# A compact order table with its gate words laid above all other buffers, and g_lo directly behind g in the first dense group

## The chip, the core and the metric

The kernel runs on one core of a Trainium2 chip. The core has a matrix engine (TensorE, PE in the profile), a vector engine (VectorE, DVE), an activation engine (ScalarE, ACT), a general engine (GpSimd, POOL), and DMA queues of which SyncE (SP) issues most. The engines run their own instruction lists in order and meet at semaphores. The metric is the device time of one execution in microseconds. TensorE's clock is granted by the chip at one of two levels, 1.2 or 2.4 GHz; the profile shows it as a share of full speed.

## The reference

Three layers run one behind the other on 2304 tokens of 512 features.

```
x   = softmax(rope(q) rope(k)^T / 8) v            # 4 x 8 heads, 576 tokens, 64 features
e   = argmax(normalize(x) normalize(emb)^T / tau)  # 8 experts, one for each token
y   = gate * (relu(x w1[e]) w2[e])                 # 512 -> 1024 -> 512
h   = y w_in                                       # 512 -> 2048, all tokens
out = (h - tanh(h)) w_out                          # 2048 -> 512
```

All in float32. Products run as three products of halves: each operand is split into a high part (hi) and the rest (lo), and hi*hi, hi*lo and lo*hi are added up.

## The kernel before

The attention comes first, then `experts`, then `dense`; each is a block in which the five engines have a list each, ordered by hand.

In `experts` the tokens are handled in 25 tiles of 128 rows, sorted by expert. VectorE builds `entry`, three words for each token: where its row lies among the experts' rows, the token's number, and its gate. GpSimd scatters them into `order_dram` (18 indirect DMAs), so that row i of that table tells of the i-th token in dense order, without the gaps between experts. SyncE loads the table back as `order`. GpSimd uses word 0 to gather rows of y, word 1 to scatter the output, and ScalarE and VectorE multiply by word 2, the gate.

In `dense` the 18 tiles are taken in 9 groups of 256 tokens. A group has 8 steps; a step is one pair of 128-column slices of the hidden layer, so there are 72 steps. In a step:

- TensorE's `up` computes h for the pair into one of three PSUM buffers (line 1770);
- ScalarE's `read_h` takes abs, tanh, a square and a relu of h (lines 1851 to 1859), VectorE's `bend_h` makes the curve for small values and copies tanh over it for large ones (lines 2015, 2018, 2024), and `take_g` subtracts it from h: that is g (line 2033);
- ScalarE's `split_g` writes g_hi (line 1873 in group 0), VectorE's `split_lo` g_lo (line 2042);
- TensorE's `down` multiplies with w_out: with four plain products in group 0 (`down_plain`, line 1783), and with seven products of sums in the later groups (`down`, line 1806), for which GpSimd adds and subtracts blocks of g (lines 1974 to 1979).

Group 0 also prepares w_out. For each of the eight pairs, SyncE loads a block (wo_raw), ScalarE's `split_w` writes its high part (line 1880), VectorE's `split_w` its low part (line 2056), and GpSimd's `sum_w` makes four sums and differences (lines 1985 to 1990). VectorE's `split_w(m)` waits for both: the high part, and the sums that GpSimd reads from the same block. TensorE's `down_plain(m)` waits for g_lo and for the low part of w_out.

TensorE runs three `up` ahead of `down`. In the fourth and fifth step of each group the y rows of the next group are turned, and ScalarE and VectorE split them into y_hi (line 1841) and y_lo (line 2049); the first `up` of the next group waits for y_lo half by half. `gather(g)` on GpSimd (line 1954) fetches these rows.

The order of group 0 ahead of its loop is what the change touches, for example on VectorE:

```
split_w(0)
bend_h(0)
take_g(0)
split_w(1)
bend_h(1)
split_lo(0)
take_g(1)
```

SBUF addresses follow from the order of allocation in `build`, and in `dense` from `free_at`, the address behind `pos_i`. `spots` lays buffers out from a given address in steps of 32 bytes.

Of the kernel before, what the change touches and what calls it, by code (L numbers as in the profile page):

```python
# [15 lines left out]
P = 128  # L16
# [35 lines left out]
COLUMNS = 3  # L52
# [4 lines left out]
assert UP == RING  # L57

# [1117 lines left out]
def experts(nc, w1, w2, w_in, token, first_x, second_half, rows, x_dram, y_dram, order_dram, id_sb, stage, w_hi, w_lo, gid, plan, raw_l, norm,  # L1176
            gate, pos_i, start, tiles_of, counts, order, y_last):
# [9 lines left out]
    with ExitStack() as ctx:  # L1187
# [15 lines left out]
        entry = sb("entry", [P, T, COLUMNS], I32)  # L1203
        token_f = sb("token_f", [P, T])
        slot_f = sb("slot_f", [P, T])
        dense_pos = sb("dense_pos", [P, T], U32)
        gaps = sb("gaps", [P, E])
        beyond = sb("beyond", [P, T, E - 1])
# [32 lines left out]
        def _(sp):  # L1241
# [25 lines left out]
            sp.dma_start(order[:], order_dram.rearrange("(t p) c -> p t c", p=P)).then_inc(order_step, 16)  # L1267

        @block.gpsimd
        def _(pool):  # L1270
# [68 lines left out]
            pool.wait_ge(order_step, 32)  # L1339
# [172 lines left out]
        def _(dve):  # L1512
# [40 lines left out]
            def enter():  # L1553
# [12 lines left out]
                nc.vector.tensor_copy(entry[:, :, 2].bitcast(F32), gate[:]).then_inc(entry_done, 1)  # L1566
# [31 lines left out]
            for i in range(GT):  # L1598
                y = rows[:, FIRST_Y + i, :]
                nc.vector.tensor_scalar(y, y, order[:, i, 2:3].bitcast(F32), None, ALU.mult)  # L1600


GT = 2
# [27 lines left out]
def dense(nc, w_out, id_sb, y_dram, w_hi, w_lo, w_at, free_at, order, y_first, y_last, out):  # L1631
# [7 lines left out]
    with ExitStack() as ctx:  # L1639
# [189 lines left out]
        def _(act):  # L1829
            def gate_y(g):  # L1830

                act.wait_ge(*gathers_of(g))
                for i in range(GT):
                    t = g * GT + i
                    nc.scalar.activation(y_sb[:, i, :], y_sb[:, i, :], ACT.Copy,
                                         scale=order[:, t, 2:3].bitcast(F32)).then_inc(gated, 1)
# [79 lines left out]
            split_w(1)  # L1916
            read_h(1)
            split_g(0)
# [26 lines left out]
        def _(pool):  # L1945
# [46 lines left out]
            sum_w(0)  # L1992

            pool.wait_ge(y_last, 16)
            gather(1)
            for m in range(1, KP):
                sum_w(m)
            for step in range(KP, LAST_PAIR):
                g, m = pair_of(step)
                combine(step)  # L2000
                if m == 1:
                    scatter(g - 1)
                if m == 2 and g + 1 < GROUPS:
                    gather(g + 1)
# [4 lines left out]
        def _(dve):  # L2009
# [124 lines left out]
def build(nc, a, out):  # L2134
# [6 lines left out]
    with ExitStack() as ctx:  # L2141
# [12 lines left out]
        start, _ = sb("start", [P, 16])  # L2154
        tiles_of, _ = sb("tiles_of", [P, 16], I32)
        counts, _ = sb("counts", [P, E], I32)
# [4 lines left out]
        with ExitStack() as inner:  # L2161
# [6 lines left out]
                    w_hi, w_lo, gid, plan, raw_l, norm, gate, pos_i, start, tiles_of, counts, order, y_last)  # L2168
        dense(nc, a["w_out"], id_sb, y_dram, w_hi, w_lo, w_at, -(-free_at // 32) * 32, order, rows[:, FIRST_Y:FIRST_Y + GT, :],
# [56 lines left out]
```

## Time and profile before

| | us |
|---|---|
| median of 3 runs | 1053.87 |
| lowest, highest | 1052.34, 1054.19 |
| the profiled execution | 1054.03 |
| its span, first to last instruction | 1051.9 |

| engine | busy us | share of the span |
|---|---|---|
| TensorE, matmul | 987.9 | 94% |
| TensorE, weight load | 909.2 | 86% |
| VectorE | 671.8 | 64% |
| GpSimd | 673.4 | 64% |
| ScalarE | 584.2 | 56% |

Attention runs to about 350 us, the experts to 626, the dense layer from there to the end. Weight loads of TensorE lie beside its matmuls. A busy share is an average over these parts, and a timeline shows for each instruction how long its engine stood idle before it, and what ended that.

### The profile page before, as it was taken

Reading aid. Unit: us, or ns where it says so; the run is one execution under the profiler, and the core shown is the slowest. Engines: PE = TensorE matmul, PEld = TensorE weight load, DVE = VectorE, ACT = ScalarE, POOL = GpSimd, SP = SyncE. Lnnn points to the kernel's source line nnn. Section 1 sums busy time; section 2 is a strip of 40 time slices with the busy share of each in tenths; the row PEclk is TensorE's granted clock in tenths of the full one; section 3 lists DMA queues with packets and bytes.
Section 4 is the critical chain, followed back from the end, with each engine's and each line's share of the span. In section 5 each row is a group of like instructions: output and inputs, shape, how many; then the busy total and the mean of one; then the engine's idle time right before and its main releaser. Section 6 shows DMA issues by size and latency. Waiting matters only on the chain. (4 is left out here: it accounts for less than half of the span.)

```text
span 1051.9 us, 20561 instructions
## 1 busy us (share of the span) xinstructions
PE 987.9 (94%) x6840; PEld 909.2 (86%) x6841; DVE 671.8 (64%) x1132; ACT 584.2 (56%) x1145; POOL 673.4 (64%) x551
## 2 busy tenths in 40 slices
PE   3999999999999799999999988999999999999994
PEld 2889999899898678888888867899999999999994
DVE  5667777777776772111111118989887888888784
ACT  2667777777776642222222226867656566565652
POOL 1998878878820049649989609355656756566463
PEclk9999999999999799999999998999999999999999
DMA  8767656566752365414432213010100101011000
GB/s 250 192 192 197 177 153 178 172 164 166 236 160 49 127 222 189 161 61 139 140 103 84 61 69 142 1 41 2 41 11 31 41 2 41 2 41 37 5 21 20
DMA packets 58953, 108.39 MB, mean 103 GB/s; under 512 B 21120, under 2 KB 26752, under 8 KB 56576
## 3 DMA queue, kind: packets, MB, share of 16 engines
q1 hardware_dynamic: 50080, 85.24, 27.9%
q0 software_dynamic: 5456, 16.02, 4.6%
q10 hardware_dynamic: 3344, 6.13, 1.7%
q8 instruction: 48, 0.79, 0.3%
q14 instruction: 25, 0.20, 0.1%
HBM read 61.93 MB, written 17.06 MB: 75 GB/s over the span
## 5 line engine op out<-in xcount | busy, mean ns | idle before, releaser
L1770 PE MATMUL hd_ps<-y_hi,w_hi 128*128 128x256 f32 x576 | 163.1, 283 | 1.6 <-DVE y_lo L2049 1.4
L1770 PE MATMUL hd_ps<-y_lo,w_hi 128*128 128x256 f32 x576 | 163.0, 283 | 0.0
L1770 PE MATMUL hd_ps<-y_hi,w_lo 128*128 128x256 f32 x576 | 162.2, 282 | 0.0
L1974 POOL TENSOR_TENSOR g_raw<-g_raw 128x128 f32<-128x128 f32 x64 | 68.0, 1062 | 142.3 <-DVE g_raw L2033 142.0
L1806 PE MATMUL m_ps<-wo_hi,g_hi 128*128 128x256 f32 x448 | 128.4, 287 | 6.0 <-DVE g_lo L2042 5.2
L1039 DVE TENSOR_REDUCE neg_max<-ps 128x1 f32<-128x576 f32 x144 | 108.1, 751 | 30.4 <-PE ps L585 27.9
L1055 DVE TENSOR_TENSOR pt_lo<-ps,pt_hi 128x512 fp32r<-128x512 f32 x144 | 99.3, 689 | 43.0 <-ACT pt_hi L802 41.2
L1806 PE MATMUL m_ps<-wo_lo,g_hi 128*128 128x256 f32 x448 | 126.6, 283 | 0.0
L1806 PE MATMUL m_ps<-wo_hi,g_lo 128*128 128x256 f32 x448 | 126.2, 282 | 0.0
L802 ACT ACTIVATE pt_hi<-ps 128x512 fp32r<-128x512 f32 x144 | 86.9, 603 | 59.7 <-PE ps L632 58.4
L1875 ACT ACTIVATE g_hi<-g_raw 128x896 fp32r<-128x896 f32 x64 | 61.0, 952 | 96.4 <-POOL g_raw L1979 96.4
L1770 PEld LDWEIGHTS hd_ps<-y_hi,w_hi 128*128 128x128 f32 x576 | 109.6, 190 | 2.6 <-DVE y_lo L2049 1.8
L1770 PEld LDWEIGHTS hd_ps<-y_lo,w_hi 128*128 128x128 f32 x576 | 109.5, 190 | 0.4
L1770 PEld LDWEIGHTS hd_ps<-y_hi,w_lo 128*128 128x128 f32 x576 | 109.8, 191 | 0.0
L781 ACT ACTIVATE probs<-ps,neg_max 128x576 f32<-128x576 f32 x128 | 95.5, 746 | 16.3 <-DVE neg_max L1039 16.0
L585 PE MATMUL ps<-k_st,q_st 128*128 128x288 f32 x512 | 95.5, 312 | 6.4 <-DMA q_st<-qk_split 4.5
L632 PE MATMUL ps<-id_sb,probs 128*128 128x128 f32 x576 | 87.9, 279 | 5.9 <-DVE pt_lo L1055 5.5
L1806 PEld LDWEIGHTS m_ps<-wo_hi,g_hi 128*128 128x128 f32 x448 | 84.4, 188 | 9.4 <-DVE g_lo L2042 8.5
L1522 DVE TENSOR_TENSOR h_lo<-ht_ps,h_hi 128x512 fp32r<-128x512 f32 x40 | 25.8, 686 | 101.8 <-ACT h_hi L1480 101.8
L656 PE MATMUL ps<-pt_hi,v_split 128*128 128x256 f32 (+1 forms) x320 | 86.1, 350 | 2.4 <-DVE pt_hi L1055 0.8
L585 PEld LDWEIGHTS ps<-k_st,q_st 128*128 128x128 f32 x512 | 77.6, 200 | 8.7 <-issue 4.0
L1806 PEld LDWEIGHTS m_ps<-wo_lo,g_hi 128*128 128x128 f32 x448 | 84.5, 189 | 0.0
(277 smaller groups left out, 2745.6 us busy)
## 6 DMA issues: line engine op xcount, KB each, us to landing
k_st<-qk_split SPq DMA_DIRECT2D x64, 288.0 KB, 4.5
raw_qk<-in_qk SPq DMA_DIRECT2D x14, 1152.0 KB, 5.1
w_stage<-in_w SPq DMA_DIRECT2D x28, 512.0 KB, 3.7
q_st<-qk_split SPq DMA_DIRECT2D x60, 144.0 KB, 3.3
y_rows<-y_row ACTq DMA_DIRECT2D x20, 256.0 KB, 2.3
raw_v<-in_v SPq DMA_DIRECT2D x32, 128.0 KB, 2.2
w_stage<-in_w_in SPq DMA_DIRECT2D x8, 512.0 KB, 3.9
wo_raw<-in_w_out SPq DMA_DIRECT2D x8, 512.0 KB, 7.2
```

What stands on the lines that cost most here:

```text
L585: last = nc.tensor.matmul(dst[:, a:z], q_st[r][u][:, at:at + P], keys[r][u][:, key:key + z - a], start=h == 0, stop=h == 1)
L632: last = nc.tensor.transpose(dst[:, j * P:(j + 1) * P], probs[r][:, j, key:key + P], id_sb[:])
L656: nc.tensor.matmul(ps[:, CUT - MAIN // 2 - P + a:CUT - MAIN // 2 - P + z], main, pt_hi[:, k, a:z], start=begin, stop=False)
L781: nc.scalar.activation(dst, score[(r + i) % 2], ACT.Exp, bias=neg_max[r][:, i:i + 1], accum_out=row_sum[r][:, i:i + 1]).then_inc(exp_done, 1)
L802: op = nc.scalar.activation(pt_hi[:, FULL if name == "M" else int(name[1]), P:P + MAIN], src, ACT.Identity)
L1039: nc.vector.tensor_reduce(neg_max[r][:, i:i + 1], score[(r + i) % 2], AX.X, ALU.max, negate=True).then_inc(max_done, 1)
L1055: nc.vector.tensor_tensor(lo_at, src, hi_at.bitcast(F32), ALU.subtract).then_inc(lo_done, 1)
L1522: nc.vector.tensor_tensor(h_lo[:, cols, :], ht_ps[f][:], h_hi[:, cols, :].bitcast(F32), ALU.subtract).then_inc(h_split, 1)
L1770: op = nc.tensor.matmul(hd_ps[step % DEPTH][:, k * G:(k + 1) * G], w[:, c, cols], y[r][:, c % 2, :], start=c == 0 and k == 0 and h == 0, s ...
L1806: op = nc.tensor.matmul(m_ps[:, bank, side, :], rows, cols[:, w, :], start=m == 0 and side == 0 and h == 0, stop=m == KP - 1 and h == 2, s ...
L1875: nc.scalar.activation(g_hi[r][:], g_raw[r][:, 1:8, :], ACT.Identity).then_inc(ghi_done, 1)
L1974: nc.gpsimd.tensor_tensor(g[:, S1, :], g[:, G21, :], g[:, G22, :], ALU.add).then_inc(sum_step, 1)
```

## The change

There are three pieces.

**The table.** An entry has four words, the gate twice. SyncE loads words 0 and 1 as `order` and words 2 and 3 as `row_gate`, with a DMA each; GpSimd's first gather by `order` waits for one more DMA. The multiplications read `row_gate`.

**The places.** `pos_i`, `gate`, `start`, `tiles_of`, `counts` and the scratch of `entry` go to fixed addresses from 221184 on, `row_gate` to 229216, above all other buffers. `spare` keeps 32 bytes open. `free_at` falls by 32 bytes, and what lies behind the tables in attention and experts by 384. In `dense` the three one-word constants go behind g_raw, which brings g_raw and g_lo down by 128 bytes.

**The order in dense's group 0.** ScalarE splits g(0) before it reads h(1); VectorE makes g_lo(0) directly behind g(0), and does the low part of w_out's pair 1 behind g(1); GpSimd waits for y_last ahead of its first sum, and gathers group 1's rows behind the sums of pair 1.

```diff
-COLUMNS = 3
+COLUMNS = 4
+HIGH = 221184
+TOP = 229216
...
+            table = order_dram.rearrange("(t p) c -> p t c", p=P)
+            sp.dma_start(order[:], table[:, :, 0:2]).then_inc(order_step, 16)
+            sp.dma_start(row_gate[:], table[:, :, 2:4]).then_inc(order_step, 16)
...
-            pool.wait_ge(order_step, 32)
+            pool.wait_ge(order_step, 48)
...
-                nc.vector.tensor_copy(entry[:, :, 2].bitcast(F32), gate[:]).then_inc(entry_done, 1)
+                nc.vector.tensor_copy(entry[:, :, 2:4].bitcast(F32), gate[:].unsqueeze(2).to_broadcast([P, T, 2])).then_inc(entry_done, 1)
...
-        bend_bias = put("bend_bias", [P, 1])
-        end_bias = put("end_bias", [P, 1])
-        pause = put("pause", [P, 1])
+        g_at = free_at + PAIR + 4 * (2 * DC * G + 8 * G + 14 * P)
         g_raw = [put(f"g_raw{r}", [P, 8, P]) for r in range(2)]
-        g_at = free_at + PAIR + 4 * (2 * DC * G + 8 * G + 14 * P) + 96
...
+        smalls = put("smalls_d", [P, 8])
+        bend_bias, end_bias, pause = (smalls[:, i:i + 1] for i in range(3))
...
             split_w(1)
+            split_g(0)
             read_h(1)
-            split_g(0)
...
-            sum_w(0)
-
             pool.wait_ge(y_last, 16)
-            gather(1)
-            for m in range(1, KP):
+            for m in range(KP):
                 sum_w(m)
+                if m == 1:
+                    gather(1)
...
             take_g(0)
+            split_lo(0)
+            bend_h(1)
+            take_g(1)
             split_w(1)
-            bend_h(1)
-            split_lo(0)
-            take_g(1)
...
-        order, _ = sb("order", [P, T, COLUMNS], I32)
-        pos_i, free_at = sb("pos_i", [P, T], U32)
-        gate, _ = sb("gate", [P, T])
-        gid, _ = sb("gid", [P, MT], U32)
...
+        order, _ = sb("order", [P, T, 2], I32)
+        sb("spare", [P, 8])
+        gid, free_at = sb("gid", [P, MT], U32)
+        put = spots(nc, HIGH)
+        pos_i = put("pos_i", [P, T], U32)
+        gate = put("gate", [P, T])
...
+        row_gate = nc.alloc_sbuf_tensor_at("row_gate", [P, T, 2], I32, offset=TOP)
```

VectorE, at the start of dense, before the change. A name's number tells buffers apart: wo_lo_10783 belongs to pair 0 of w_out, wo_lo_10784 to pair 1; g_raw_10823 is g(0), g_raw_10824 g(1).

```order
L2056 TENSOR_TENSOR wo_lo_10783<-wo_raw_10791,wo_hi_10775 128x1024
L2015 SCALAR_TENSOR_TENSOR curve_10816<-curve_10816 128x512
L2018 SCALAR_TENSOR_TENSOR curve_10816<-curve_10816,hd_ps 128x512
L2023 MEMSET pause 128x1
L2024 COPY_PREDICATED curve_10816<-mag,tanh 128x512
L2033 TENSOR_TENSOR g_raw_10823<-hd_ps,curve_10816 128x512
L2056 TENSOR_TENSOR wo_lo_10784<-wo_raw_10792,wo_hi_10776 128x1024
L2015 SCALAR_TENSOR_TENSOR curve_10817<-curve_10817 128x512
L2018 SCALAR_TENSOR_TENSOR curve_10817<-curve_10817,hd_ps 128x512
L2023 MEMSET pause 128x1
L2024 COPY_PREDICATED curve_10817<-mag,tanh 128x512
L2042 TENSOR_TENSOR g_lo_10825<-g_raw_10823,g_hi_10818 128x512
L2033 TENSOR_TENSOR g_raw_10824<-hd_ps,curve_10817 128x512
```

The same place in the changed kernel, where wo_lo_10796 is pair 0 and wo_lo_10797 pair 1.

```order
L2059 TENSOR_TENSOR wo_lo_10796<-wo_raw_10804,wo_hi_10788 128x1024
L2018 SCALAR_TENSOR_TENSOR curve_10829<-curve_10829 128x512
L2021 SCALAR_TENSOR_TENSOR curve_10829<-curve_10829,hd_ps 128x512
L2026 MEMSET smalls_d 128x1
L2027 COPY_PREDICATED curve_10829<-mag,tanh 128x512
L2036 TENSOR_TENSOR g_raw_10833<-hd_ps,curve_10829 128x512
L2045 TENSOR_TENSOR g_lo_10835<-g_raw_10833,g_hi_10831 128x512
L2018 SCALAR_TENSOR_TENSOR curve_10830<-curve_10830 128x512
L2021 SCALAR_TENSOR_TENSOR curve_10830<-curve_10830,hd_ps 128x512
L2026 MEMSET smalls_d 128x1
L2027 COPY_PREDICATED curve_10830<-mag,tanh 128x512
L2036 TENSOR_TENSOR g_raw_10834<-hd_ps,curve_10830 128x512
L2059 TENSOR_TENSOR wo_lo_10797<-wo_raw_10805,wo_hi_10789 128x1024
```

g_lo of step 0 has moved up five rows, and the low part of w_out's pair 1 is behind g of step 1. Both lists are the same from the next row on.

GpSimd, at the start of dense, before the change: the sums of pair 0 end in t_raw_10799.

```order
L1990 TENSOR_TENSOR t_raw_10799<-wo_raw_10791 128x256
L1954 DMA y_sb<-y_rows,order 128x512 x2
L1985 TENSOR_TENSOR wo_raw_10792<-wo_raw_10792 128x256
L1987 TENSOR_TENSOR wo_raw_10792<-wo_raw_10792 128x256
L1989 TENSOR_TENSOR wo_raw_10792<-wo_raw_10792 128x256
L1990 TENSOR_TENSOR t_raw_10800<-wo_raw_10792 128x256
```

The same place in the changed kernel.

```order
L1994 TENSOR_TENSOR t_raw_10812<-wo_raw_10804 128x256
L1989 TENSOR_TENSOR wo_raw_10805<-wo_raw_10805 128x256
L1991 TENSOR_TENSOR wo_raw_10805<-wo_raw_10805 128x256
L1993 TENSOR_TENSOR wo_raw_10805<-wo_raw_10805 128x256
L1994 TENSOR_TENSOR t_raw_10813<-wo_raw_10805 128x256
L1958 DMA y_sb<-y_rows,order 128x512 x2
```

The gather has moved behind the four sums of pair 1.

## Rows read from the trace of the kernel before

**Rows 1.** Busy time by stretch, columns: stretch, length, engines, clock, DMA.
```profile
100.00:300.00 200.00, 194.18 (x1492) 182.17 (x1491) 149.02 (x270) 146.37 (x351) 163.49 (x71) 1.00 0.65 186
646.20:652.10 5.90, 5.88 (x15) 4.71 (x16) 5.61 (x7) 4.72 (x9) 5.67 (x7) 0.50 0.00 0
652.10:667.00 14.90, 14.90 (x103) 13.72 (x102) 14.56 (x19) 10.68 (x19) 14.43 (x13) 1.00 0.01 1
677.00:978.00 301.00, 299.79 (x2467) 295.62 (x2467) 254.69 (x394) 195.14 (x317) 181.41 (x240) 1.00 0.08 26
```

**Rows 2.** Timeline of TensorE: start, us, line, tiles, [idle before <- releaser].
```profile
639.02 0.38 PE L1770 MATMUL hd_ps<-y_hi,w_hi 128*128 128x256 f32 x1 [0.19 <-DVE g_raw L2033]
646.22 0.79 PE L1783 MATMUL m_ps<-wo_hi,g_hi 128*128 128x512 f32 x1 [4.10 <-DVE g_lo L2042]
...
677.15 0.39 PE L1770 MATMUL hd_ps<-y_hi,w_hi 128*128 128x256 f32 x1 [0.43 <-DVE y_lo L2049]
```

**Rows 3.** Chain of waits, 560 to 680 us: start, us, what.
```profile
676.39 0.71 DVE y_lo L2049
```

**Rows 4.** Timeline of VectorE, first dense group.
```profile
634.12 1.29 DVE L2056 TENSOR_TENSOR wo_lo<-wo_raw,wo_hi 128x1024 fp32r<-128x1024 f32 x1 [4.81 <-POOL t_raw L1990]
635.34 0.68 DVE L2015 SCALAR_TENSOR_TENSOR curve<-curve 128x512 f32<-128x512 f32 x1
...
636.87 1.36 DVE L2024 COPY_PREDICATED curve<-mag,tanh 128x512 f32<-128x512 uint32 x1
638.27 0.69 DVE L2033 TENSOR_TENSOR g_raw<-hd_ps,curve 128x512 f32<-128x512 f32 x1
640.41 1.68 DVE L2056 TENSOR_TENSOR wo_lo<-wo_raw,wo_hi 128x1024 fp32r<-128x1024 f32 x1 [1.45 <-POOL t_raw L1990]
642.01 1.21 DVE L2015 SCALAR_TENSOR_TENSOR curve<-curve 128x512 f32<-128x512 f32 x1
643.25 0.69 DVE L2018 SCALAR_TENSOR_TENSOR curve<-curve,hd_ps 128x512 f32<-128x512 f32 x1
...
644.07 1.00 DVE L2024 COPY_PREDICATED curve<-mag,tanh 128x512 f32<-128x512 uint32 x1
644.97 1.20 DVE L2042 TENSOR_TENSOR g_lo<-g_raw,g_hi 128x512 fp32r<-128x512 f32 x1
646.09 0.68 DVE L2033 TENSOR_TENSOR g_raw<-hd_ps,curve 128x512 f32<-128x512 f32 x1
646.89 1.23 DVE L2015 SCALAR_TENSOR_TENSOR curve<-curve 128x512 f32<-128x512 f32 x1
```

**Rows 5.** Timeline of GpSimd, and landing of its first gather.
```profile
633.27 0.74 POOL L1990 TENSOR_TENSOR t_raw<-wo_raw 128x256 f32<-128x256 f32 x1
...
635.42 1.41 POOL L1954 DMA_INDIRECT y_sb<-y_rows,order  x1 [0.30 <-issue]
...
DMA to landing us min/median/max: 6.4/6.6/6.7
```

**Rows 6.** Timeline of ScalarE, first dense group.
```profile
638.33 0.60 ACT L1851 ACTIVATE mag<-hd_ps 128x512 f32<-128x512 f32 x1 [1.88 <-DVE curve L2024]
...
639.30 0.73 ACT L1858 ACTIVATE curve<-mag,bend_bias 128x512 f32<-128x512 f32 x1
...
640.53 0.62 ACT L1873 ACTIVATE g_hi<-g_raw 128x512 fp32r<-128x512 f32 x1
```

**Rows 7.** Timeline of VectorE once GpSimd's sums are over.
```profile
674.02 0.77 DVE L2024 COPY_PREDICATED curve<-mag,tanh 128x512 f32<-128x512 uint32 x1
```

**Rows 8.** Line 1880 of ScalarE: duration ns min/median/max, first and last start.
```profile
L1880 ACT ACTIVATE wo_hi<-wo_raw x8: 1043/1048/1061, 631.0 to 678.3; 128x1024 fp32r<-128x1024 f32 x8
```

**Rows 9.** Line 1267's load of the order: landing; GpSimd's last weight split.
```profile
DMA to landing us min/median/max: 6.1/6.1/6.1
...
592.04 2.41 POOL L1290 TENSOR_TENSOR w_lo<-w_stage,w_hi 128x1024 fp32r<-128x1024 f32 x1
...
577.54 0.43 SPq L1267 DMA_DIRECT2D order<-order_rows  x1
```

More of the change, by code:

```diff
@@ L1176, in experts @@
 def experts(nc, w1, w2, w_in, token, first_x, second_half, rows, x_dram, y_dram, order_dram, id_sb, stage, w_hi, w_lo, gid, plan, raw_l, norm,
-            gate, pos_i, start, tiles_of, counts, order, y_last):
+            gate, pos_i, start, tiles_of, counts, order, row_gate, high_at, y_last):
     with ExitStack() as ctx:
@@ L1202, in experts @@
         y_row = sb("y_row", [P, D])
[L1203 to L1208, printed above, removed]
+        put = spots(nc, high_at)
+        entry = put("entry", [P, T, COLUMNS], I32)
+        token_f = put("token_f", [P, T])
+        slot_f = put("slot_f", [P, T])
+        dense_pos = put("dense_pos", [P, T], U32)
+        gaps = put("gaps", [P, E])
+        beyond = put("beyond", [P, T, E - 1])
         xt_ps = ctx.enter_context(nc.psum_tensor("xt_ps", [P, DC, P], F32))
@@ L1266, in _ @@
             sp.wait_ge(rows_moved, 16 * T)
-            sp.dma_start(order[:], order_dram.rearrange("(t p) c -> p t c", p=P)).then_inc(order_step, 16)
+            table = order_dram.rearrange("(t p) c -> p t c", p=P)
+            sp.dma_start(order[:], table[:, :, 0:2]).then_inc(order_step, 16)
+            sp.dma_start(row_gate[:], table[:, :, 2:4]).then_inc(order_step, 16)
         @block.gpsimd
@@ L1599, in _ @@
                 y = rows[:, FIRST_Y + i, :]
-                nc.vector.tensor_scalar(y, y, order[:, i, 2:3].bitcast(F32), None, ALU.mult)
+                nc.vector.tensor_scalar(y, y, row_gate[:, i, 0:1].bitcast(F32), None, ALU.mult)
 GT = 2
@@ L1628, with dense @@
 BANK_FREE = (1, 3, 6, 7)
-def dense(nc, w_out, id_sb, y_dram, w_hi, w_lo, w_at, free_at, order, y_first, y_last, out):
+def dense(nc, w_out, id_sb, y_dram, w_hi, w_lo, w_at, free_at, order, row_gate, y_first, y_last, out):
     with ExitStack() as ctx:
@@ L1835, in gate_y @@
                     nc.scalar.activation(y_sb[:, i, :], y_sb[:, i, :], ACT.Copy,
-                                         scale=order[:, t, 2:3].bitcast(F32)).then_inc(gated, 1)
+                                         scale=row_gate[:, t, 0:1].bitcast(F32)).then_inc(gated, 1)
             def split_y(g, half):
@@ L2149, in build @@
         id_sb, _ = sb("id_sb", [P, P])
-        order, _ = sb("order", [P, T, COLUMNS], I32)
-        pos_i, free_at = sb("pos_i", [P, T], U32)
-        gate, _ = sb("gate", [P, T])
-        gid, _ = sb("gid", [P, MT], U32)
-        start, _ = sb("start", [P, 16])
-        tiles_of, _ = sb("tiles_of", [P, 16], I32)
-        counts, _ = sb("counts", [P, E], I32)
+        order, _ = sb("order", [P, T, 2], I32)
[4 more added lines that the diff above has]
+        gate = put("gate", [P, T])
+        start = put("start", [P, 16])
+        tiles_of = put("tiles_of", [P, 16], I32)
+        counts = put("counts", [P, E], I32)
+        high_at = HIGH + 4 * (24 + 24 + 16 + 16 + E)
+        row_gate = nc.alloc_sbuf_tensor_at("row_gate", [P, T, 2], I32, offset=TOP)
         plan, _ = sb("plan", [P, ROWS, MT], I32)
@@ L2167, in build @@
             experts(nc, a["w1"], a["w2"], a["w_in"], a["token_id"], first_x, second_half, rows, x_dram, y_dram, order_dram, id_sb, stage,
-                    w_hi, w_lo, gid, plan, raw_l, norm, gate, pos_i, start, tiles_of, counts, order, y_last)
-        dense(nc, a["w_out"], id_sb, y_dram, w_hi, w_lo, w_at, -(-free_at // 32) * 32, order, rows[:, FIRST_Y:FIRST_Y + GT, :],
+                    w_hi, w_lo, gid, plan, raw_l, norm, gate, pos_i, start, tiles_of, counts, order, row_gate, high_at, y_last)
+        dense(nc, a["w_out"], id_sb, y_dram, w_hi, w_lo, w_at, -(-free_at // 32) * 32, order, row_gate, rows[:, FIRST_Y:FIRST_Y + GT, :],
               y_last, out)
```

## The prediction

> **What bounds the kernel now.** I read the busy time by stretch first, then TensorE's stalls, then the chain of waits, then the other engines' timelines around the longest stall. The reader is to see in the stretches that TensorE is busy 97% of the attention (194.18 of 200 us) and 99.6% of the dense part behind its first group (299.79 of 301) [rows 1]. Only shorter TensorE work or shorter TensorE stalls can move such a stretch. The changed code in the program's order sits in the first dense group, where TensorE has two stalls: 4.10 us before the first plain product of group 0 (line 1783), released by VectorE's g_lo, and 0.43 us before the second half of the first product of group 1, released by VectorE's y_lo [rows 2]. After the 4.10 us the granted clock is 0.50 for 5.9 us, TensorE's level of 1.2 GHz instead of 2.4 [rows 1]. It looks as if 4.10 us plus half of 6.8 us of slow clock (the row's 5.9 us are part of it), some 7.5 us, lay there to be had.
>
> But the chain of waits says otherwise: it runs through VectorE up to y_lo at 676.39 [rows 3] and only then, at 677.15, joins TensorE [rows 2]. In 652.1 to 667 VectorE is busy 14.56 of 14.90 us [rows 1]. So in this group VectorE's queue sets when TensorE may enter group 1, and TensorE had by then worked off its debt, all but nothing: it came to that point at 676.7 and waited 0.43. **The question for the order is how much earlier or later VectorE gets to y_lo.**
>
> **The change part by part.** I write (0), (1) for the pair of 128-column slices of the hidden layer that an instruction works on.
>
> *The order of VectorE, ScalarE and GpSimd in group 0.* From the first split of w_out, at 634.12, to the end of g_raw(0), at 638.96, VectorE now runs wo_lo(0) 1.29, curve 0.68, curve with PSUM, copy 1.36, g_raw 0.69 [rows 4]. GpSimd issues a gather beside the first two [rows 5], and they are at their short durations; beside GpSimd's sums the same operations take 1.68 (wo_lo) and 1.21 to 1.23 (curve), while the one that reads PSUM stays at 0.69, and a copy takes 1.00 against 0.77 once GpSimd is quiet [rows 4, 7]. The change puts the four sums of pair 1 where the gather is and the gather behind them. So wo_lo(0) grows by about 0.4 and curve by 0.5, and the copy, at 1.36 the dearest of its kind, goes to about 1.0: 0.4 + 0.5 - 0.4 = **+0.5 us**. Bounds: no contention at all (-0.4, the copy alone gains) to all of it with no gain on the copy (+1.0).
>
> From the end of g_raw(0) to the curve of (2), at 646.89, it takes 7.93 us now: 1.45 of waiting (wo_lo(1) needs the last sum of pair 1, which releases it), wo_lo(1) 1.6, curve 1.2, curve with PSUM 0.72, pause and copy 1.0, g_lo(0) 1.1, g_raw(1) 0.8 [rows 4]. Afterwards: VectorE waits for ScalarE's g_hi(0), 0.62 [rows 6] and two handovers, 0.7; meanwhile ScalarE could not start on h(1), since the split of g now stands ahead of it in its queue. Now it starts abs(1) at 638.33, before g_raw(0) is done, and has the square at 640.03, 1.70 later [rows 6]; in the new order it starts at about 0.6 behind g_raw(0), so the square is there at 2.3. VectorE does g_lo(0) in 0.7 (1.2 if a sum is beside it, which the same wait would cover) and waits until 2.35. Then curve 1.24, curve 0.72, copy 1.1, g_raw 0.7, wo_lo(1) 1.7: 2.35 + 5.46 = 7.8. That is **-0.1 us**. A wait of 1.45 goes and waits of 0.7 and 0.95 come. Bounds: -0.7 (curve(1) finds no sum beside it) to +0.3 (the copy stays at 1.36).
>
> Everything VectorE does from there to y_lo is the same list, and GpSimd's sums, whose next pair starts after the gather in both orders, go on beside it. Sum: +0.4 us on the queue that releases TensorE.
>
> *What TensorE makes of it.* Its 4.10 us stall goes: g_lo(0) is done at about 641, while product 3 runs until about 642. But g_raw(1) is only 1 us earlier than now, and g_lo(1), which now comes behind wo_lo(1) and the next bend, no earlier: TensorE runs dry again before the second plain product, for 2.5 to 3 us (g_raw(1) at 645.6 lets product 4 run to 648.4; g_lo(1) ends near 651), and in pieces of 1 to 2 us up to y_lo. What it saves early it waits later; at y_lo it leaves when VectorE lets it. The 0.43 us of slack is the only part in which TensorE itself was late, and it is on the wrong side to give anything.
>
> *GpSimd's gather and its wait for y_last.* The gather goes some 3.5 us later; its rows land 6.4 to 6.7 us after issue [rows 5], so at about 648, and ScalarE first reads them in the third step of the loop, behind the product that VectorE's queue puts near 657; no one waits. y_last is waited for ahead of the first sum, but ScalarE waits for it too ahead of its first split, which began at 631.0 [rows 8]; GpSimd's first four sums ended at 634.0 [rows 5]. It costs nothing. If y_last were late, both would have been held already.
>
> *Order table.* Four words a row instead of three: the 18 scatters stay 18. The load, 2304 pieces of 12 bytes that landed 6.1 us after issue at 577.54 [rows 9], becomes two loads of 8 byte pieces. Side by side they land near 584, one behind the other near 590. What needs them is GpSimd's gather behind its last weight split, which ends at 594.45 [rows 9]. Cost 0; uncovered it would be 6.1 less 10.8 of slack. The wider copy of the gate (36 words instead of 18) stands in the expert part, where TensorE is the busy engine: 0, or 0.02 on an operation of 0.2.
>
> *Addresses.* The buffers of the attention and the experts behind the tables move down by 384 bytes, those of dense by 32, g by 128. ScalarE's split of w_out writes eight buffers at eight different places, one of them at an odd multiple of 32 bytes, and takes 1043 to 1061 ns [rows 8]: place is worth under 2% there, and the stretches where the moves are largest are TensorE's [rows 1]. I take 0, with 1 us either way as bounds, of 10 ns on about 100 such instructions in a row.
>
> The profiled execution took 1054.03 us, 2.1 more than its span and 0.16 over the median of 1053.87. With +0.4: 1054.4 on its own time, **1054.3** on the median. With both bounds of the order (-1.1 to +1.3) and of the addresses the forecast's own range is 1052 to 1056.
>
> The Trainium skill ("SBUF — State Buffer", section "Who interferes with whom") says that a VectorE instruction with two inputs in SBUF and a GpSimd instruction that reads SBUF share a port pair as an exclusive lock, the later one waiting for the whole of the other. The rows show 0.55 us of delay against GpSimd sums of 0.73, so a sum is in part over when VectorE asks. By the rule at its worst the two moved contentions would cost 1.5 us instead of 0.9, and the time would be 1054.9.
>
> **Rivals.**
> (a) *The stall and the slow clock are given back*, fully or half. TensorE's stall is the longest since the attention and its slow clock follows at once. If VectorE's queue had air before y_lo, up to 4.10 + 3.4 = 7.5 us would come: 1046.4; half would be 1050. Against it: 14.56 of 14.90 busy, and the chain. To gain over 2.1 us VectorE would have to shed four contentions of 0.55 that it meets now.
> (b) *The slow clock moves to a worse place.* Today it falls right behind the long stall, when TensorE has 30 us to make up for it. In the new order TensorE has several stalls of 1 to 3 us, the last ones around 669 to 671 (waiting for y_lo's first half). If the clock falls after one of those, it lies over the entry into group 1, where TensorE is the bound from then on: 3.4 us of slow clock cost 1.7, 6.8 cost 3.4. With +0.4 that is 1056.0 to 1057.7. It decides as soon as the slow stretch reaches beyond 677. For it: half clock was granted behind this kernel's 4.10 us stall; against it: the 0.43 us stall at 677 is followed by 1.00 [rows 1], and the early stalls, which are the long ones, have the whole group behind them to be made up in.
> The Trainium skill ("TensorE: Matmul & The Clock Gate", section "What's actually happening") has the full clock as something recent activity earns and idling loses. By it alone, fewer idle microseconds at a time would mean no slow clock at all, which here gives nothing as VectorE is the bound.
> (c) *Place matters after all*, by more than the row shows: 2.5 us either way, 1051.4 or 1056.4. Nothing in the profile speaks for it.
> (d) *The order does nothing of what it says*: the first product still waits for wo_lo or ScalarE. Same time within 0.2%.
>
> **Chances.** The forecast 0.60, (a) 0.12, (b) 0.14, (c) 0.10, (d) 0.04. A measurement of this kernel tells a change from none at about 0.2%, 2.1 us. Faster: (a), half of (c), and 0.01 of tails: 0.18. Slower: (b), half of (c), and 0.03 of more contention than bounded: 0.22. Same: 0.60. The range 1051.0 to 1057.0 leaves out most of (a) and the far end of (b).
>
> **What would show it.** Right: TensorE's stall before line 1783's first product is gone, a stall of 2 to 3 us stands before its second, y_lo(1,1) ends at 677 to 678, wo_lo(0) takes 1.6 or more, ScalarE's abs(1) starts behind g_hi(0). In the stretch behind that, TensorE's start in group 1 to the end is as long as before. Wrong: VectorE's last y_lo of group 0 before 675.5 (then contention or waiting was sized wrongly), granted clock below 1 after 677, or stretches before 626 that differ by over 0.5 us.

## The result, and the profile after

The changed kernel takes 1046.3 us (median of 6 runs, 1045.17 to 1048.62), the kernel before 1053.59 in the same comparison (6 runs, 1052.34 to 1055.43). The ratio is 0.9933 with a 95% interval of 0.9918 to 0.9948: 0.7% faster. The prediction said 1054.3, no change, with a range of 1051.0 to 1057.0. It was wrong, and on the side that it held least likely.

The profiled execution of the changed kernel took 1047.67 us, with a span of 1045.2 against 1051.9. I compare the starts of the same ScalarE instructions in both traces:

| stretch, by the times of before | before us | after us | difference |
|---|---|---|---|
| start to 363.7, attention | 363.74 | 362.64 | -1.10 |
| to 392.4, start of the experts | 28.64 | 26.58 | -2.06 |
| to 592.3, experts | 199.93 | 197.60 | -2.33 |
| to 625.1, last expert tiles | 32.83 | 33.12 | +0.29 |
| to 669.4, dense group 0 | 44.27 | 44.72 | +0.45 |
| to 1030.2, dense groups 1 to 8 | 360.79 | 356.69 | -4.10 |
| to the end | 21.71 | 23.86 | +2.15 |

The group on which the prediction spent its working came out near the forecast, +0.45 where +0.4 was said; the part on the prediction shows that this was in the main chance. The time came from two long stretches in which, by the busy shares, nothing could be had: TensorE is busy nearly all the time there, before and after. These are the windows of the changed kernel; the columns are those of [rows 1], whose first and fourth row the first and the fourth of these answer to. The second is the place of the old slow clock, the third the stretch that ends 4.8 us earlier than the one of [rows 1].

```profile
100.00:300.00 200.00, 194.14 (x1495) 182.43 (x1494) 148.99 (x272) 146.34 (x351) 163.33 (x70) 1.00 0.66 187
646.20:652.10 5.90, 5.68 (x36) 5.07 (x36) 5.73 (x8) 4.20 (x8) 5.67 (x6) 1.00 0.01 3
647.30:662.20 14.90, 14.09 (x87) 12.26 (x86) 14.56 (x19) 10.70 (x19) 14.43 (x13) 1.00 0.00 1
677.00:978.00 301.00, 298.79 (x2509) 294.92 (x2509) 257.18 (x398) 197.59 (x321) 183.14 (x244) 1.00 0.08 26
1020.00:1045.00 25.00, 12.45 (x70) 11.75 (x69) 9.88 (x17) 4.96 (x8) 7.46 (x10) 0.72 0.05 21
```

The row to look at is 677 to 978. TensorE is busy 298.79 us instead of 299.79, and yet it runs 2509 products instead of 2467. The share of busy time says that the engine is full. It does not say how fast it goes while it is full: the busy columns come from modelled ends, and products overlap. What one product costs is read from the distance of its start to the next one's. Of the last stretch, 1020 to 1045, the granted clock of 0.72 is the point: this execution lost part of its gain at the end, where before had 1.00.

TensorE's timeline in the experts, blocks of 24 products into h_ps: the second and the last product of a block stand here, 22 products apart. First the kernel before:

```profile
454.63 0.40 PE L1362 MATMUL h_ps<-w_lo,x_hi 128*128 x1
...
459.76 0.40 PE L1362 MATMUL h_ps<-w_hi,x_lo 128*128 x1
```

The changed kernel:

```profile
450.99 0.40 PE L1367 MATMUL h_ps<-w_lo,x_hi 128*128 x1
...
456.03 0.40 PE L1367 MATMUL h_ps<-w_hi,x_lo 128*128 x1
```

5.13 us against 5.04 for 22 products: 233.3 against 229.4 ns each, by starts in nanoseconds. The duration column is 0.40 in both and shows nothing of it. A tile has 48 such products (24 here and 24 of the second layer, into y_ps), and tile follows tile every 12.52 us before and 12.35 after; 16 tiles lie between 392 and 592, which by these rows would be 2.7 us; 2.33 were measured.

The same in the dense layer, blocks of 21 products of `down`, 20 products apart, pair 0 to 6. Before:

```profile
812.06 0.29 PE L1806 MATMUL m_ps<-wo_hi,g_hi 128*128 128x256 f32 x1
...
814.45 0.28 PE L1806 MATMUL m_ps<-wo_hi,g_lo 128*128 128x256 f32 x1
```

Changed kernel, a block of pair 0 to 6, then one of pair 7:

```profile
805.86 0.28 PE L1810 MATMUL m_ps<-wo_hi,g_hi 128*128 128x256 f32 x1
...
808.13 0.28 PE L1810 MATMUL m_ps<-wo_hi,g_lo 128*128 128x256 f32 x1
...
816.26 0.28 PE L1810 MATMUL m_ps<-wo_hi,g_hi 128*128 128x256 f32 x1
...
818.66 0.28 PE L1810 MATMUL m_ps<-wo_hi,g_lo 128*128 128x256 f32 x1
```

2.39 us before; 2.27 in the first block of the changed kernel, 113.4 ns a product; and 2.40, 120.0 ns, in pair 7 of the same kernel. Pair 7 of w_out is the only one that lies among the buffers that moved, so it moved together with g_hi and its distance from it is what it was (g_lo came 96 bytes nearer). These rows suggest what the experiments below then test: **the time of a product depends on how far apart its two operands lie in SBUF.** The 2.27 us are the best blocks, not the mean: of the 53 whole blocks of pairs 0 to 6 in groups 1 to 8, 21 run at 113 ns in the changed kernel and none before; the means are 115.5 and 119.0 ns.

From TensorE's first product of group 1 to the last `up` product, 351.86 us became 347.87. Sorted by kind, `up` behind `up` gave 1.87 of it (1471 spacings), `down` behind `down` 3.49 (1233), changes between kinds 0.66, and spacings above 0.33 us, the stalls, took back 2.03. What TensorE waits for from 677 us on, before and then after:

```profile
PE m_ps L1806 <- DVE g_lo L2042: 5.2, 4, 1.9
```

```profile
PE m_ps L1810 <- DVE g_lo L2045: 5.4, 7, 1.9
```

(us in total, times, the longest.) Most of both, with the longest of 1.9 us, stands behind the last `up` product. Up to there these waits are 0.4 us in one piece before and 1.7 us in five after, and the spacings above 0.33 us are 9 before and 12 after: with faster products VectorE's g_lo is last more often.

### The profile page after: what moved, and what is told of

It reads as the page before. It is cut to its first block and busy times, and to the rows that moved or that the text cites. A ratio compares the mean times of both kernels' runs of the same rounds, so it can differ in the third digit from the quotient of the medians.

```text
span 1045.2 us, 20563 instructions
## 1 busy us (share of the span) xinstructions
PE 977.8 (94%) x6840; PEld 902.5 (86%) x6841; DVE 672.1 (64%) x1132; ACT 584.0 (56%) x1145; POOL 676.4 (65%) x551
## 5 line engine op out<-in xcount | busy, mean ns | idle before, releaser
L1810 PEld LDWEIGHTS m_ps<-wo_hi,g_lo 128*128 128x128 f32 x448 | 86.0, 192 | 0.0
```

The source lines that it names most:

```text
L1810: op = nc.tensor.matmul(m_ps[:, bank, side, :], rows, cols[:, w, :], start=m == 0 and side == 0 and h == 0, stop=m == KP - 1 and h == 2, s ...
```

## The experiments

**Theory P (places).** The moved buffers make TensorE's products shorter. **Theory O (order).** The stall of 4.10 us and the slow clock behind it were worth their time after all, or the new order shifts what the later groups meet. Later, **theory R (relative)**: what counts is the distance between the stationary and the moving operand, by its remainder from dividing by 512 bytes, not where either lies. All slices of the operands begin at multiples of 512 bytes within their buffers, so one remainder stands for a whole kind of product. In what follows a distance is the address of x, h, y or g less that of its weights (w1, w2, w_in, w_out), as this remainder. In the experts and in `down` these weights are the moving operand and x, h or g the stationary one; in `up` it is the other way round. Dense's buffers count from `free_at`, the address at which `pos_i` begins (in the changed kernel `gid`). Spacings are means over all neighbouring products of a kind in a trace.

### The new places with the old order

Against the changed kernel; ScalarE stands here, VectorE and GpSimd go back likewise.

```diff
-            split_g(0)
             read_h(1)
+            split_g(0)
```

> The changed kernel with the three lists of dense's group 0 in their old order: table and places are changed, the order is not. Theory P (the places of the buffers shorten TensorE's spacing from matmul to matmul, the order of group 0 costs 0.4 us): about 1045.9 us, 0.7% faster than before; spacing behind w_lo,x_hi in the experts about 227 ns as in the changed kernel (233 before); TensorE's 4.1 us stall ahead of the first plain product is there again. Theory O (the order gives the 7 us): same as before, 1053.6, within 0.2%.

Measured: 1046.45 us, ratio to before 0.9944 (0.9931 to 0.9956). TensorE's timeline has the stall again:

```profile
642.34 0.79 PE L1787 MATMUL m_ps<-wo_hi,g_hi 128*128 128x512 f32 x1 [4.11 <-DVE g_lo L2046]
```

The whole gain is there with the old order and the old stall: O falls. That it is the places and not the table, which this kernel has in its new form too, is shown further down, where the gain goes with the table unchanged.

### The new order with the old places

Against the kernel before; ScalarE stands here, VectorE and GpSimd change likewise.

```diff
+            split_g(0)
             read_h(1)
-            split_g(0)
```

> The kernel before with the three lists in the new order and nothing else. Theory P: 1054.0 us (before +0.4), within 0.2% of before, spacing 233 ns as before. Theory O: 1046.3, 0.7% faster.

Measured: 1052.1 us, ratio 1.0005 (0.9995 to 1.0014). The order alone is worth nothing. This kernel also shows which rows of the table above are no effect of the change: its trace is 1.39 us ahead of before at 60 us, where nothing is edited, and 3.08 us shorter from 363.7 to 392.4, with all its spacings as before. Half clock lay over the start of the experts in some executions and not in others (granted clock 0.69 from 360 to 380 us before, 0.87 after). So of the -6.70 in the span about -6.0 belongs to the change (-2.33 + 0.45 - 4.10), and the rest, with the 2.15 lost at the end, is what executions of one kernel differ by. Even of the +0.45 most is of this kind, as said below.

### Dense 32 bytes up in the kernel before

```diff
-        dense(nc, a["w_out"], id_sb, y_dram, w_hi, w_lo, w_at, -(-free_at // 32) * 32, order,
+        dense(nc, a["w_out"], id_sb, y_dram, w_hi, w_lo, w_at, -(-free_at // 32) * 32 + 32, order,
```

and the three constants behind g_raw, as in the changed kernel. All large buffers of dense then begin at multiples of 64 bytes.

> The kernel before with dense's own buffers 32 bytes higher (so that they lie at multiples of 64, as after the change) and the one-word constants behind g, which brings g 64 bytes down. Experts and attention untouched. Theory P with the multiple of 64 as what counts in dense: the spacing in hd_ps and m_ps falls by 1 to 2 ns, 1728 and 1344 matmuls, 2 to 4 us: 1050 to 1051.5. If what counts is another property of the address, or not the address at all: 1053.6.

Measured: 1054.99 us, ratio 1.0029 (1.0018 to 1.0041): slower, which neither side expected. The question was whether alignment makes the difference. A multiple of 64 alone brings nothing; distances of y and g went from 224 to 256, and every product of `up` and `down` went to 120.0 ns, the slowest value seen:

```profile
810.32 0.28 PE L1805 MATMUL m_ps<-wo_hi,g_hi 128*128 128x256 f32 x1
...
812.72 0.28 PE L1805 MATMUL m_ps<-wo_hi,g_lo 128*128 128x256 f32 x1
```

### The experts' buffers back at their old places

```diff
+        sb("pad", [P, 96])
         plan, _ = sb("plan", [P, ROWS, MT], I32)
```

Attention and experts are then where they were before, dense keeps the new places.

> The changed kernel with 384 bytes of padding ahead of the tables, so that the buffers of attention and experts lie where they lay before; dense's places, table and order as changed. Theory P: the experts' spacing is back at 233 ns and 2 to 4 us are lost: 1048.5 to 1050. If the places of the experts' buffers don't count: 1046.3.

Measured: 1048.18 us, ratio 0.9963 (0.9950 to 0.9976). The experts are back at 233.3 ns a product and at 200.39 us from 392 to 592; `down` stays at 115.6, groups 1 to 8 at 356.23 us. By the traces the experts' places gave 2 to 3 us and dense's places, at some 4 us, the larger rest. The table and the order are those of the changed kernel, so the table did not give the experts' part.

### Four distances

Four kernels, one profiled execution each; edits against the changed kernel. Experts at 256, dense at 160:

```diff
+        sb("pad", [P, 16])
         plan, _ = sb("plan", [P, ROWS, MT], I32)
-        dense(nc, a["w_out"], id_sb, y_dram, w_hi, w_lo, w_at, -(-free_at // 32) * 32, order,
+        dense(nc, a["w_out"], id_sb, y_dram, w_hi, w_lo, w_at, -(-free_at // 32) * 32 - 32, order,
```

> The changed kernel with 64 bytes of padding ahead of the tables (experts' buffers 64 higher) and dense's buffers 32 lower. Theory R (what counts is the distance of TensorE's stationary operand from its moving one, modulo 512 bytes; seen so far in the experts: 64 slow, 192 fast; in dense: 0, 224 and 256 slow to middling, 192 fast): experts' x_hi lies 256 from w_hi, so about 233 ns as at 256 in dense; dense at 160, next to 192: 115.5 to 117.5 ns. Theory A (only the absolute address counts, a multiple of 64 or not): experts as in the changed kernel, 227 ns, since both addresses are multiples of 64; dense slower than 117, since its buffers are back at odd multiples of 32.

1050.48 us. The experts have the shortest products so far; this is its block of h_ps, 4.99 us for 22 products:

```profile
451.71 0.40 PE L1367 MATMUL h_ps<-w_lo,x_hi 128*128 x1
...
456.70 0.40 PE L1367 MATMUL h_ps<-w_hi,x_lo 128*128 x1
```

But `down` is at 119.8, and the gain in dense is gone, with table and order as changed. Both guesses of theory R missed here: it took 256 for slow in the experts and 160 for nearly as fast as 192 in dense. The other theory, absolute places, foresaw the slow dense but not the faster experts. So this kernel alone decides nothing between them; it gives two more points. Experts and dense at 320:

```diff
-        sb("spare", [P, 8])
-        gid, free_at = sb("gid", [P, MT], U32)
+        row_gate, free_at = sb("row_gate", [P, T, 2], I32)
+        free_at = 183232
...
+        gid = spots(nc, HIGH + 2048)("gid", [P, MT], U32)
+        sb("pad", [P, 32])
```

> The changed kernel with experts' buffers 128 higher and dense's 128 higher (row_gate stands behind order, gid high up). Theory R: both distances are 320 modulo 512. If the slow distances have a period of 128, this is as fast as 192 (227 to 231 ns, 115.5 ns); if the period is 256 or 512, 320 is slow like 64 (233 ns, 119 to 120).

1051.04 us: the experts at 233.3 as with 64, `down` at 115.9 and groups 1 to 8 at 357.99 us, nearly as with 192. Neither of the two answers expected for 320 fits both parts: it is slow in the experts and fast in dense. Experts at 448:

```diff
+        sb("pad", [P, 64])
         plan, _ = sb("plan", [P, ROWS, MT], I32)
```

> The changed kernel with experts' buffers 256 higher, dense untouched. Distance 448 modulo 512. Period of 256: as fast as 192, 227 to 231 ns. Period of 512: unknown, between 226 and 234.

1046.73 us, all spacings of the experts as with 192. And a change of the absolute places, with the weights of all layers 32 bytes higher: dense's y and g lie where the changed kernel has them, but at distance 160; x and h moved with the weights:

```diff
+        sb("base_pad", [P, 8])
         w_hi, w_at = sb("w_hi", [P, 2, CHUNKS * CHUNK], F32R)
...
-        dense(nc, a["w_out"], id_sb, y_dram, w_hi, w_lo, w_at, -(-free_at // 32) * 32, order,
+        dense(nc, a["w_out"], id_sb, y_dram, w_hi, w_lo, w_at, -(-free_at // 32) * 32 - 32, order,
```

> The changed kernel with everything up to the experts' buffers 32 bytes higher, both operands alike, and dense's own buffers at the addresses of the changed kernel while the weights w_hi, w_lo and wo are 32 higher. Theory R: experts' distance stays 192, so 227 to 231 ns as changed; dense's distance is 160, as in s1, so the same spacing as s1. Theory A: the experts' spacing changes, and dense's stays that of the changed kernel (115.5 in g, 115 to 116.6 in y).

1052.07 us. Its blocks, h_ps in the experts and then `down`, pair 5:

```profile
451.75 0.40 PE L1367 MATMUL h_ps<-w_lo,x_hi 128*128 x1
...
456.80 0.40 PE L1367 MATMUL h_ps<-w_hi,x_lo 128*128 x1
...
807.85 0.28 PE L1810 MATMUL m_ps<-wo_hi,g_hi 128*128 128x256 f32 x1
...
810.25 0.28 PE L1810 MATMUL m_ps<-wo_hi,g_lo 128*128 128x256 f32 x1
```

5.05 us for 22 products, as in the changed kernel (5.04), and 2.40 for 20, against its 2.27. The experts, moved as a whole, are as in the changed kernel (227.6, 229.7, 231.1 ns by kind). Dense, with y and g unmoved, is as in the first of these four kernels, whose distance it shares: 117.7 and 119.8 ns here, 117.8 and 119.8 there. That is theory R against a rule of absolute places, in both directions. Over all kernels, those of the next part included:

| distance | experts, 512 columns: ns, and us from 392 to 592 | `up`, 256 columns: ns | `down`, pairs 0 to 6: ns | groups 1 to 8: us |
|---|---|---|---|---|
| 0 | | 119.3 (third y buffer) | 119.6 (pair 7) | |
| 64 | 233.3; 199.9 to 200.7 | | | |
| 160 | | 117.8 | 119.8 | 361.8, 362.0 |
| 192 | 229.4; 197.5 to 198.0 | 115.9 | 115.4 to 115.9; 116.6 to 116.7 with all three y buffers at 192 | 356.2 to 357.3 |
| 224 (before) | | 118.2 | 119.0 | 360.7, 360.8 |
| 256 | 227.1, in one kernel 228.5; 195.6 to 196.9 | 120.0 | 120.0 | 363.0 |
| 320 | 233.3; 199.9 | 116.5 | 115.9 | 358.0 |
| 448 | 229.4; 197.5 | | | |

(The experts of before lie at 64, of the changed kernel at 192. In before, g_lo lies at 320, g_hi at 224; the mean is over both.) In the experts 64 equals 320 and 192 equals 448: what counts there repeats every 256 bytes. In dense 0 and 256 are alike too. The best remainder is not the same for both shapes: of those tried 256 is the best for 512 columns and the worst for 256 columns.

The starts show what a mean hides. Spacings in ns of one block of h_ps, worked out from the starts:

```
before, 64    236 231 236 230 236 231 236 231 236 230 236 231 236 231 236 ...
changed, 192  236 232 232 226 229 231 226 229 232 226 229 232 226 229 231 ...
at 256        232 231 227 227 226 227 227 226 227 227 226 227 227 226 227 ...
```

(The line at 256 is of the first of the four kernels.) Behind a short run-in the products lock into a rhythm of two or three spacings, or nearly one, to the end of the block. A mean of 229.4 is a mixture of 226, 229 and 232.

### Better than the changed kernel

Theory R says what else to move. Experts at 256 with dense left alone:

```diff
+        sb("pad", [P, 16])
         plan, _ = sb("plan", [P, ROWS, MT], I32)
```

> The changed kernel with a pad of 64 bytes in front of plan: in attention and experts all buffers behind the tables lie 64 bytes higher, so that x and h lie at a multiple of 256 bytes from the weights (remainder 256 of 512) instead of 192. Dense is untouched. Theory R (the spacing of TensorE's products depends on the distance between its two operands): h_ps with w_hi, x_hi goes from 231.2 to 226.8 ns, with w_hi, x_lo from 229.7 to 227.4, dense stays at 115.0 to 116.6; the experts take about 1.2 us less than in the changed kernel, ratio to the kernel before about 0.992. Rival (the one run at this distance was an accident, or belonged to dense's other places): spacing and time as in the changed kernel, ratio 0.993 to 0.994.

Measured: 1043.92 us (1042.49 to 1046.57), before beside it 1053.24, ratio 0.9912 (0.9896 to 0.9929). The 392 to 592 stretch takes 196.85 us, 0.75 less than in the changed kernel. But the spacing is 229.8 ns for w_hi, x_hi where 226.8 was expected: at the start of a block 9 or 10 spacings go like 229, 233, 236, 224, 231, 236, 228, 233, 231 before they lock at 227. The same buffers at the same places, in the first kernel at 256 and in the two below, lock after 2 to 5. Why this one doesn't is open. The interval overlaps that of the changed kernel (0.9918 to 0.9948), which was measured at another time: by this row alone the step from the changed kernel is not shown in the time, only the 0.75 us in the experts.

The third y buffer at 192:

```diff
-        y_hi = [(put_y if r == 2 else put)(f"y_hi{r}", [P, 2, G], F32R) for r in range(3)]
-        y_lo = [(put_y if r == 2 else put)(f"y_lo{r}", [P, 2, G], F32R) for r in range(3)]
-        mag = put("mag", [P, 2 * G])
-        tanh = put("tanh", [P, 2 * G])
+        y_hi = [put(f"y_hi{r}", [P, 2, G], F32R) for r in range(3)]
+        y_lo = [put(f"y_lo{r}", [P, 2, G], F32R) for r in range(3)]
+        mag = put_y("mag", [P, 2 * G])
+        tanh = put_y("tanh", [P, 2 * G])
```

> The changed kernel with four buffers of dense exchanged: y_hi2 and y_lo2, the third buffer of the ring, lie beside the other two at remainder 192 from the weights instead of 0, and mag and tanh, which TensorE never reads, take their place. Theory R: the third of the up products that read this buffer goes from 119.3 ns to 115.0 to 116.6, as the other two thirds: 576 products by 3.4 ns is 2.0 us less, time 1044.3, ratio 0.991 to 0.992. Rival (the third buffer is slow because of its region or its turn in the ring): 119.3 ns stays and the time stays at 1046.3. Second rival (mag and tanh at the low address slow ScalarE or VectorE): up faster, but the first group longer by up to 1 us.

Measured: 1047.42 us, ratio 0.9944 (0.9929 to 0.9958): no gain on the changed kernel's 0.9933. Here y_hi2 and y_lo2 are the only operands of TensorE that moved, and the spacing came as theory R has it: the third buffer's products fell from 119.3 to 115.5 ns, and `up` behind `up` from 172.69 to 170.36 us. The time did not follow. `down` behind `down` rose from 149.35 to 150.73 us, with its buffers untouched: 12 of its 53 blocks run at 113 ns instead of 21. That this is so because other products precede them is my reading. The changes between kinds took 0.51 us more and the spacings above 0.33 us 0.19 more; TensorE waits for VectorE's g_lo more often:

```profile
PE m_ps L1810 <- DVE g_lo L2045: 7.3, 11, 1.9
```

Of 2.3 us saved in `up` 0.25 arrive at the last `up` product.

Both edits together:

```diff
+        sb("pad", [P, 16])
...
+        y_hi = [put(f"y_hi{r}", [P, 2, G], F32R) for r in range(3)]
+        mag = put_y("mag", [P, 2 * G])
```

> Both edits: the 64 bytes in front of plan, and the third y buffer at remainder 192. Theory R: the gains add up, 1.2 + 2.0 us below the changed kernel: 1043.1, ratio about 0.990. Rival: one of the two gives nothing, then 1044 to 1045, or neither, then 1046.3.

Measured: 1043.74 us, ratio 0.9908 (0.9894 to 0.9922). The experts are at 227.1 throughout, 196.24 us. The ratio cannot be told from that of the first edit, and is not the sum of two gains. And both with the old order of group 0, against the last kernel:

```diff
-            split_g(0)
             read_h(1)
+            split_g(0)
```

> As the kernel with both edits, but with the old order of the first dense group. The order was found to give nothing: within 0.5 us of the kernel with both edits and the new order, with the 4.1 us stall of TensorE back ahead of the first plain product. If the new order is worth something once the rest of dense is faster, this one is over 1 us slower.

Measured: 1043.18 us (1040.13 to 1046.76), ratio 0.9906 (0.9887 to 0.9925). The order makes no difference here either. These three kernels are 0.9% faster than the kernel before and cannot be told from one another. Their 16 executions take 1040.1 to 1046.8 us, those of the changed kernel 1045.2 to 1048.6. The first is the one to keep: one line, 64 bytes.

## Why the prediction was wrong, step by step

**Addresses: "I take 0, with 1 us either way as bounds". This is the step that failed.** They were worth about 6.4 us. The working took ScalarE's split of w_out [rows 8] as the row that shows what place is worth, and found under 2%. That was true (1043 to 1062 ns after) and the wrong engine: the stretches where the moves are largest were seen to be TensorE's [rows 1], and that was used to close the question, not to open it. ScalarE's split reads one operand; a product of TensorE reads two, stationary and moving, and TensorE is busy almost without a break in 560 us of the span. 1.7% of a product in the experts and 1 to 3% in dense are, over such stretches, more than anything that an order in one group can give. The bound of 1 us was "10 ns on about 100 instructions"; it was 4 ns on some 970 and 1 to 4 on some 2900. The kernel before held only a hint: the third y buffer and the two others, pair 7 and the seven others, lie at different distances, and their spacings (119.2 and 118.2; 118.9 and 119.0) differ little. In the experts the starts of identical products alternated between 236 and 231 ns, which a question about place could have begun with. The prediction's own sign of being wrong, stretches before 626 us that differ by over 0.5 us, came true: the experts from 392 to 592 alone differ by 2.33.

**Rival (c), "place matters after all", at 0.10 with "nothing in the profile speaks for it"**, was the right mechanism at 2.5 us either way, and too small by more than half.

**Rival (a), 1046.4 us**, is nearly the measured number and has nothing to do with it: with the old order and the stall of 4.11 the time is 1046.45, and with the new order and without that stall it is 1052.1 at the old places.

**"The queue of VectorE up to y_lo, +0.4 us": the number came by chance.** ScalarE's instruction at 669.4 came 4.76 us earlier, at 625.1 it was 5.20 ahead; y_lo(1,1) starts at 671.63, 4.76 earlier than in [rows 3]. VectorE in the changed kernel, in the columns of [rows 4]:

```profile
629.33 1.67 DVE L2059 TENSOR_TENSOR wo_lo<-wo_raw,wo_hi 128x1024 fp32r<-128x1024 f32 x1 [5.22 <-POOL t_raw L1994]
630.92 1.22 DVE L2018 SCALAR_TENSOR_TENSOR curve<-curve 128x512 f32<-128x512 f32 x1
...
633.00 0.99 DVE L2027 COPY_PREDICATED curve<-mag,tanh 128x512 f32<-128x512 uint32 x1
...
634.03 0.69 DVE L2036 TENSOR_TENSOR g_raw<-hd_ps,curve 128x512 f32<-128x512 f32 x1
635.42 1.32 DVE L2045 TENSOR_TENSOR g_lo<-g_raw,g_hi 128x512 fp32r<-128x512 f32 x1 [0.70 <-ACT g_hi L1877]
637.00 0.88 DVE L2018 SCALAR_TENSOR_TENSOR curve<-curve 128x512 f32<-128x512 f32 x1 [0.26 <-ACT curve L1862]
...
642.15 1.23 DVE L2018 SCALAR_TENSOR_TENSOR curve<-curve 128x512 f32<-128x512 f32 x1
...
671.63 0.68 DVE L2052 TENSOR_TENSOR y_lo<-yt_ps,y_hi 128x512 fp32r<-128x512 f32 x1
```

wo_lo(0) 1.67 (1.7 said), curve 1.22 (1.2), copy 0.99 (1.0): the term of +0.5 is +0.55, and the two contentions cost 0.38 and 0.54 us, less than the 0.73 of a whole sum each that the Trainium skill ("SBUF — State Buffer", section "Who interferes with whom") would give at its worst. From the end of g_raw(0), 634.72, to curve(2) it is 7.43, not 7.8: 0.07 less up to curve(1), 0.15 less in the bend and g_raw(1), and 0.16 less in wo_lo(1). That term was -0.1 and measured -0.5. So the order's own two terms nearly cancel, and the missing 0.4 us is something else: measured from 625.1, wo_lo(0) starts 0.4 later than before. The fourteen traces tell which part is the order's:

| us | old order, 4 kernels | new order, 10 kernels |
|---|---|---|
| ScalarE's instruction at 625.1 to the start of wo_lo(0) | 8.83 to 9.55 | 8.73 to 9.39 |
| from there to the end of g_raw(0) | 4.79 to 4.85 | 5.40 to 5.46 |
| from there to curve(2) | 7.92 to 7.93 | 7.42 to 7.46 |
| from there to y_lo(1,1) | 24.03 to 24.07 | 23.97 to 24.03 |

The second row is +0.6, the third -0.5, the last -0.04: the order costs 0.1 us. The first row varies by some 0.7 us with either order, and the trace of before and that of the changed kernel happened to lie 0.4 apart in it.

**TensorE's stalls: right in kind, the size in part.** Its timeline:

```profile
634.78 0.44 PE L1774 MATMUL hd_ps<-y_hi,w_hi 128*128 128x256 f32 x1 [2.76 <-DVE g_raw L2036]
...
639.24 0.39 PE L1787 MATMUL m_ps<-wo_hi,g_hi 128*128 128x512 f32 x1
...
646.42 0.51 PE L1787 MATMUL m_ps<-wo_hi,g_hi 128*128 128x512 f32 x1 [1.52 <-DVE g_lo L2045]
...
659.23 0.50 PE L1787 MATMUL m_ps<-wo_hi,g_hi 128*128 128x512 f32 x1 [0.70 <-DVE g_lo L2045]
...
667.01 0.63 PE L1756 MATMUL yt_ps<-id_sb,y_sb 128*128 128x128 f32 x4 [1.92 <-DVE y_lo L2052]
...
672.37 0.38 PE L1774 MATMUL hd_ps<-y_hi,w_hi 128*128 128x256 f32 x1 [0.54 <-DVE y_lo L2052]
```

The 4.10 us stall of [rows 2] is gone: the first plain product follows at once. The wait ahead of the second is 1.52, where 2.5 to 3 was said; over the ten kernels with the new order it is 1.4 to 2.7, and 2.58 with the new order alone. The largest, 2.76, stands where [rows 2] had 0.19: TensorE came to the fourth `up` sooner, since no half clock lay ahead of it (before has 3.4 us of it from 628.2 on). Over all fourteen traces this wait is under 0.9 us where half clock lies there and 1.2 to 2.8 where none does. Waits of 0.70 and 1.92 behind it are the "pieces of 1 to 2 us". At the entry into group 1 it waits 0.54 (0.43 before). What was saved early was waited later, as said.

**The slow clock, rival (b): did not come at the entry.** It is 1.00 through 677 to 978. It was granted at half for 3.4 us from 635.0 on, behind the 2.76 us stall, and for 10.2 us from 1024.1 on, in a stall of 1.85; in before two stalls of 1.85 at the same place left it at 1.00. With that second stretch go the +2.15 at the end; the other kernels with these places have less of it, and the changed kernel's median lies 1.4 us below its profiled execution.

**Gather, y_last, order table: 0, as said.** The two loads landed 4.6 and 6.1 us after issue, at 578.8 and 580.8, side by side, and GpSimd's gather by `order` started at 591.35, right behind its weight split.

## What to carry to other kernels

Where TensorE is the bound, read the distance from one product's start to the next one's, by kind and by buffer, before the busy share; if equal products differ, sweep the distance of moving and stationary operand in steps of 32 or 64 bytes. It costs a pad, changes nothing in the program, and each shape of product has its own best remainder. Any edit that adds or removes a small buffer can shift all of these at once: judge such an edit only with the places held, and measure the whole kernel, since a gain in one kind of product can be lost in the next kind and in waits for other engines.

## What the runs showed of the hardware

A float32 product with 512 moving columns took 227.1, 229.4 or 233.3 ns from start to start, one with 256 columns 115.4 to 120.0 ns as a mean of its kind (113.4 in the best blocks), at a granted clock of 1.00 and with the same instructions, by the distance of its operands. The pattern repeats every 256 bytes where it was tried (64 and 320, 192 and 448 in the experts). Within a block the products lock into a rhythm of one to three spacings. Distance is not all of it: at 256 the experts' blocks took 227.1 ns a product in three kernels and 228.5 in another, and `down` at 192 went from 115.5 to 116.7 ns when only the third y buffer and two buffers that TensorE does not read were exchanged.

The Trainium skill ("SBUF — State Buffer", section "Who interferes with whom") gives TensorE two independent read ports, for the moving operand and for the weight load, and says that it never waits on anyone. As to independent, the traces differ: 2.7% of a product in the experts and up to 4% in dense depend on where its two operands lie to each other. That the weight load for the next product meets the reads of the current one is my reading; no run separates the two streams, and it is argued, not shown.
